# Last-stage weights: four pieces split under the experts, eight in the first token tile, and the experts' zero rows written ahead of their regions

### Which function is being tuned?

```python
# experts: D = 320, F = 1024
e_idx = argmax(x @ w_gate)
for e in range(8):
    mask = e_idx == e
    h = maximum(x[mask] @ w1[e], 0.0)
    out[mask] = gate_w[mask, None] * eom[mask, e, None] * (h @ w2[e])
# last layer: d_model = 320, d_ff = 1536
rms = sqrt(mean(x * x, axis=-1, keepdims=True) + 1e-06)
xn = x / rms * rms_g
g = xn @ w_gate
val = xn @ w_val
result = (g * sigmoid(g) * val) @ w_out
```

### Which lines change?

Four of the twelve pieces are still loaded and split under expert tiles, now tiles 5 to 8. The fifth is loaded near the end of the expert tiles, the others behind it in the last stage, each once the piece before has been split; ScalarE and VectorE do their part in blocks 1 to 8 of the first token tile, three blocks ahead of the block that uses it. A piece now holds the gate and the value columns of one block, which takes five transfers in place of four. The zero rows go to fixed places, ahead of each region, three before the first expert tile's rows are loaded and six after; each region starts behind them, and a tile that would read past its region's last row starts earlier and takes rows that were done before, or zeros. The expert tiles' results are therefore stored in falling order of rows, so that what is right overwrites what is not.

```diff
+EARLY = 4
+FIRST_PIECE = 5
+AHEAD = 3
+ZERO_FIRST = 3
...
-        gv_raw = sb("gv_raw", [P, KB, WCOLS], F32, ge)
+        gv_raw = sb("gv_raw", [P, KB, 2, P], F32, ge)
...
             def c_load(t):
-                yr = y_sorted[bass.ds(t * TC, TC), :].rearrange("(s p) n -> p s n", p=P)
+                yr = y_sorted[bass.ds((NTC - 1 - t) * TC + TE, TC), :].rearrange("(s p) n -> p s n", p=P)
...
-            for n in range(TE // TS):
-                sp.dma_start(x_by_expert[IDLE + n * TS:IDLE + (n + 1) * TS], zero[:]).then_inc(zero_rows, 16)
+            def zero_ahead(e):
+                sp.dma_start(x_by_expert[e * RS:e * RS + TE, :].rearrange("(s p) n -> p s n", p=P),
+                             zero[:].unsqueeze(1).to_broadcast([P, TE // P, XW])).then_inc(zero_rows, 16)
+            for e in range(ZERO_FIRST):
+                zero_ahead(e)
             for g in range(FIRST_PICK + 1):
                 rows_scattered(g)
             x_load(0, TE, row)
+            for e in range(ZERO_FIRST, E + 1):
+                zero_ahead(e)
...
-            sp.wait_ge(cnt_table, 1)
-            for e in range(E):
-                n_e = sp.value_load(cnti[0:1, e:e + 1], min_val=0, max_val=NTOK)
-                sp.dma_start(x_by_expert[bass.ds(n_e + e * RS, TE), :].rearrange("(s p) n -> p s n", p=P),
-                             zero[:].unsqueeze(1).to_broadcast([P, TE // P, XW])).then_inc(zero_rows, 16)
...
                 wait(sp, wlast_lo, 3 * n)
                 sp.sem_inc(sync_turn, 1)
-                c = bass.ds(n * WCOLS, WCOLS)
-                sp.dma_start(gv_raw[:, 0:2], wgv[0:2 * P, c].rearrange("(k p) n -> p k n", p=P)).then_inc(wlast_in, 16)
+                for v in range(2):
+                    c = bass.ds(v * F2 + n * P, P)
+                    sp.dma_start(gv_raw[:, 0:2, v], wgv[0:2 * P, c].rearrange("(k p) n -> p k n", p=P)).then_inc(wlast_in, 16)
                 for r in range(2):
-                    sp.dma_start(gv_raw[r * 64:r * 64 + TAIL, 2], wgv[2 * P:DM, c]).then_inc(wlast_in, 16)
+                    sp.dma_start(gv_raw[r * 64:r * 64 + TAIL, 2], columns_of(wgv[2 * P:DM], n)).then_inc(wlast_in, 16)
                 sp.dma_start(out_raw[:], wou[bass.ds(n * P, P), :]).then_inc(wlast_in, 16)
...
+            last_load(EARLY)
             expert_store(NTE - 2, TS)
             expert_store(NTE - 1, TS)
             sp.wait_ge(e_stored, 16 * NTE)
-            with sp.Fori(1, NTC) as t:
+            def next_rows(t):
                 sp.wait_ge(c_idx, t)
                 sp.wait_ge(ct_made, t)
                 sp.sem_inc(sync_turn, 1)
                 c_load(t)
+            last_load(EARLY + 1)
+            next_rows(1)
+            for n in range(EARLY + 2, NPIECE):
+                last_load(n)
+            with sp.Fori(2, NTC) as t:
+                next_rows(t)
...
# VectorE's tables: the last start that stays inside a region, and the row that a tile reads from
+            pair(dve.tensor_scalar(last_row, end, -float(IDLE + TE), None, ALU.add),
+                 dve.tensor_scalar(last_row_half, end, -float(IDLE + TS), None, ALU.add))
...
+            tab(dve.scalar_tensor_tensor(out=by_tile[:, 11], in0=by_tile[:, 10], scalar=float(IDLE), in1=by_tile[:, 4], op0=ALU.add, op1=ALU.min))
+            dve.tensor_copy(rowi[:], by_tile[:, 11]).then_inc(tables_ready, 1)
...
# ScalarE
-            def tile(t, last):
+            def tile(t, last, first=False):
                 for f in range(NF2):
                     sigmoid(t, f)
                     if f:
                         hv_high(t, f - 1)
+                    if first and EARLY <= f + AHEAD < NPIECE:
+                        last_high(f + AHEAD)
                     if f == 7 and not last:
                         root(t + 1)
...
# VectorE
                 for f in range(NF2):
                     silu(t, f)
+                    if first and EARLY <= f + AHEAD < NPIECE:
+                        last_low(f + AHEAD)
                     if f == 2:
                         c_index(t)
...
# TensorE
-            def gate_value(t, f):
+            def gate_value(t, f, first=False):
                 n = NF2 * t + f
+                if first:
+                    pe.wait_ge(wlast_lo, 3 * f + 3)
```

More of the change, by code:

```diff
@@ L129, in build @@
         tiles_begun = sb("tiles_begun", [P, NTE * E], F32)
-        by_expert = sb("by_expert", [P, 22, E], F32)
+        by_expert = sb("by_expert", [P, 24, E], F32)
         picking = sb("picking", [P, 5 + NPICK, E], F32)
@@ L134, in build @@
         pick_row = sb("pick_row", [P, NPICK], I32)
-        by_tile = sb("by_tile", [P, 10, NTE], F32)
+        by_tile = sb("by_tile", [P, 12, NTE], F32)
         zero = sb("zero", [P, XW], F32)
@@ L139, in build @@
         expi = sb("expi", [P, NTE], I32)
-        cnti = sb("cnti", [P, E], I32)
         stori = sb("stori", [P, NTE], I32)
@@ L300, in build @@
         meta_moved = sem("meta_moved")
-        cnt_table = sem("cnt_table")
         tables_ready = sem("tables_ready")
@@ L360, in of_width, with columns_of, last_columns @@
             return x.rearrange("p (a t) -> p a t", a=2)[:, :, 0:w]
+        def columns_of(w, n):
+            return w.rearrange("k (v f q) -> k v f q", v=2, q=P)[:, :, bass.ds(n, 1)].rearrange("k v f q -> k v (f q)")
+        def last_columns(w, n):
+            return w.rearrange("p k (v f q) -> p k v f q", v=2, q=P)[:, :, :, bass.ds(n, 1)].rearrange("p k v f q -> p k v (f q)")
         def by_parity(w):
@@ L551, in _ @@
             row = row_of(2)
-            sp.wait_ge(zero_rows, 16 * (E + TE // TS))
+            sp.wait_ge(zero_rows, 16 * (E + 1))
             rows_scattered(NC - 1)
@@ L561, in last_load @@
                 sp.sem_inc(sync_turn, 1)
-                c = bass.ds(n * WCOLS, WCOLS)
-                sp.dma_start(gv_raw[:, 0:2], wgv[0:2 * P, c].rearrange("(k p) n -> p k n", p=P)).then_inc(wlast_in, 16)
+                for v in range(2):
+                    c = bass.ds(v * F2 + n * P, P)
+                    sp.dma_start(gv_raw[:, 0:2, v], wgv[0:2 * P, c].rearrange("(k p) n -> p k n", p=P)).then_inc(wlast_in, 16)
                 for r in range(2):
-                    sp.dma_start(gv_raw[r * 64:r * 64 + TAIL, 2], wgv[2 * P:DM, c]).then_inc(wlast_in, 16)
+                    sp.dma_start(gv_raw[r * 64:r * 64 + TAIL, 2], columns_of(wgv[2 * P:DM], n)).then_inc(wlast_in, 16)
                 sp.dma_start(out_raw[:], wou[bass.ds(n * P, P), :]).then_inc(wlast_in, 16)
-            expert_store(0, TE, 0)
-            last_load(0)
+            expert_store(0, TE, NTOK)
             expert_loads(3, TE)
-            expert_store(1, TE, TE)
-            last_load(1)
+            expert_store(1, TE, NTOK - TE)
             sp.wait_ge(store_rows, 1)
-            with sp.Fori(4, NFULL) as j:
+            with sp.Fori(4, FIRST_PIECE + 1) as j:
                 expert_loads(j, TE)
                 expert_store(j - 2, TE)
-                last_load(j - 2)
+            with sp.Fori(FIRST_PIECE + 1, FIRST_PIECE + 1 + EARLY) as j:
+                expert_loads(j, TE)
+                expert_store(j - 2, TE)
+                last_load(j - FIRST_PIECE - 1)
+            with sp.Fori(FIRST_PIECE + 1 + EARLY, NFULL) as j:
+                expert_loads(j, TE)
+                expert_store(j - 2, TE)
             for j in range(NFULL, NFULL + 2):
@@ L643, in constants @@
                                    pattern=[[1, P]], channel_multiplier=-1).then_inc(const_made, 1)
-                for t, pattern, base in ((earlier_first[:], [[-1, E]], E), (region_start[:], [[RS, E]], 0),
+                for t, pattern, base in ((earlier_first[:], [[-1, E]], E), (region_start[:], [[RS, E]], TE),
                                          (unit_start[:], [[0, E], [TS, NK]], 0),
@@ L898, in last_high @@
             def last_high(n):
-                act.wait_ge(wlast_in, 64 * n + 64)
-                nc.scalar.activation(w_gv_hi[:, :, bass.ds(n * WCOLS, WCOLS)], gv_raw[:], ACT.Copy).then_inc(wlast_hi, 1)
+                act.wait_ge(wlast_in, 80 * n + 80)
+                nc.scalar.activation(last_columns(w_gv_hi, n), gv_raw[:], ACT.Copy).then_inc(wlast_hi, 1)
                 nc.scalar.activation(w_out_hi[:, bass.ds(n, 1)].rearrange("p f n -> p (f n)"), out_raw[:], ACT.Copy).then_inc(wlast_hi, 1)
@@ L919, in _ @@
             e_step(0)
[L920 to L924, removed]
+            with act.Fori(1, FIRST_PIECE) as j:
+                e_step(j)
+            with act.Fori(FIRST_PIECE, FIRST_PIECE + EARLY) as j:
+                e_step(j, piece=j - FIRST_PIECE)
+            with act.Fori(FIRST_PIECE + EARLY, NFULL - 1) as j:
+                e_step(j)
+            e_step(NFULL - 1, w_next=TS)
+            e_step(NFULL, TS, TS)
             def root(t):
@@ L972, in tile @@
                 o_copy(t, last)
-            tile(0, False)
+            tile(0, False, True)
             with act.Fori(1, NTC - 1) as t:
@@ L1292, in _ @@
```

(39 more changed lines are left out.)

### What did one profiled run look like?

One profiled execution on the slowest core, in us unless ns is written; L12 is line 12 of the kernel. 1 busy time (PEld: TensorE's weight loads), 2 busy tenths in 40 slices (PEclk: granted clock), 3 DMA queues, 4 the chain that ended last, 5 costly groups with the idle time before them and its releaser, 6 DMA issues.

```text
span 852.1 us, 18327 instructions
## 1 busy us (share of the span) xinstructions
PE 815.3 (96%) x6220; PEld 732.3 (86%) x6221; DVE 515.3 (60%) x1085; ACT 394.2 (46%) x727; POOL 153.7 (18%) x234
## 2 busy tenths in 40 slices
PE   6999999787999999999989999999999999999994
PEld 3877887677999999999988898888888888888884
DVE  5488888795887877888764353354354354354331
ACT  5555555354777777687742323322323233233221
POOL 3667877520000000000000001001001001001001
PEclk9999999697999999999999999999999999999998
DMA  6677779589999898899911002001000100100000
GB/s 188 161 188 205 218 209 268 163 271 292 303 280 281 253 291 285 248 288 309 310 44 38 1 1 69 1 1 38 30 0 31 37 0 31 37 0 31 1 1 31
DMA packets 74605, 115.72 MB, mean 136 GB/s; under 512 B 10920, under 2 KB 43208, under 8 KB 74552
## 3 DMA queue, kind: packets, MB, share of 16 engines
q1 hardware_dynamic: 71864, 106.37, 42.7%
q0 software_dynamic: 2688, 8.68, 2.8%
HBM read 97.18 MB, written 17.83 MB: 135 GB/s over the span
## 4 chain that ended last, share of the span: by engine, by line
PE 80%; DMA 6%; DVE 4%; issue 3%; SPq 3%; ACT 2%; POOL 1%; DVEq 0%; POOLq 0%; ACTq 0%
PE psum L1582 41%; PE psum L1705 5%; PE psum L1704 5%; PE psum L1703 5%; PE psum L1655 3%; PE psum L1657 3%; PE psum L1656 3%; PE psum L1480 3%; PE psum L1525 2%; PE psum L1501 2%; PE psum L1548 2%; DMA w_raw<-w 2%; PE psum L1495 1%; PE psum L1539 1%; PE psum L1574 1%
## 5 line engine op out<-in xcount | busy, mean ns | idle before, releaser
L1438 DVE TENSOR_TENSOR gated_lo<-gated,gated_hi 128x512 fp32r<-128x512 f32 x72 | 49.9, 692 | 182.2 <-ACT gated_hi L942 182.2
L937 ACT ACTIVATE sigm_sb<-psum 128x512 f32<-128x512 f32 x72 | 43.1, 598 | 251.3 <-PE psum L1582 251.3
L1582 PE MATMUL psum<-nT_hi,w_gv_hi 128*128 128x512 f32 x432 | 122.8, 393 | 1.8 <-DVE nT_lo L1425 1.8
L1582 PE MATMUL psum<-nT_lo,w_gv_hi 128*128 128x512 f32 x432 | 122.5, 392 | 0.0
L1582 PEld LDWEIGHTS psum<-nT_lo,w_gv_hi 128*128 128x128 f32 x432 | 81.5, 189 | 18.0
L767 POOL DMA_INDIRECT out<-out_rows,slot_idx x24 | 23.3, 969 | 389.7 <-ACT out_rows L951 384.2
L1582 PEld LDWEIGHTS psum<-nT_hi,w_gv_hi 128*128 128x128 f32 x432 | 79.0, 189 | 14.6 <-issue 2.1
L1582 PE MATMUL psum<-nT_hi,w_gv_lo 128*128 128x512 f32 x288 | 89.1, 391 | 0.0
L1703 PE MATMUL psum<-w_out_hi,gated_hi 128*128 128x320 f32 x288 | 89.1, 309 | 0.0
L1705 PE MATMUL psum<-w_out_hi,gated_lo 128*128 128x320 f32 x288 | 89.0, 309 | 0.0
L1704 PE MATMUL psum<-w_out_lo,gated_hi 128*128 128x320 f32 x288 | 88.9, 309 | 0.0
(11 more groups left out here) (226 smaller groups left out, 1581.4 us busy)
## 6 DMA issues: line engine op xcount, KB each, us to landing
w_raw<-w SPq DMA_DIRECT2D x38, 640.0 KB, 6.0
w_raw<-w SPq DMA_DIRECT2D x38, 512.0 KB, 4.6
w_raw<-w SPq DMA_DIRECT2D x76, 128.0 KB, 4.9
kv_tok<-tok SPq DMA_DIRECT2D x24, 324.0 KB, 6.0
qk_sb<-qk SPq DMA_DIRECT2D x48, 160.0 KB
x_tile<-x_by_expert SPq DMA_DIRECT2D x12, 386.0 KB, 3.2
y_sorted<-y_tile SPq DMA_DIRECT2D x12, 323.0 KB, 5.2
og_tok<-o_tok SPq DMA_DIRECT2D x24, 160.0 KB, 6.9
```

The lines of the kernel that those rows point to most:

```text
L937: nc.scalar.activation(sigm_sb[f % 2][:], bank[2 * (f % 2)][:], ACT.Sigmoid).then_inc(sig_ready, 1)
L1438: dve.tensor_tensor(gated_lo[f % 4][:], gated[f % 2][:], gated_hi[f % 4][:].bitcast(F32), ALU.subtract).then_inc(hv_lo, 1)
L1582: m = mm(dst, w, x, start=(n == 0), stop=(n == len(terms) - 1))
```

### What were the times without the change?

| what | value |
|---|---|
| time, median of 3 runs | 854.25 us (853.2 to 856.1) |
| profiled execution | 854.07 us, span 852.1 us |
| TensorE busy | 815.3 us, 96% of the span |
| VectorE, ScalarE, GpSimd busy | 60%, 46%, 18% of the span |
| sigmoid (L937), low half (L1438), mean of one | 598 ns, 692 ns |
| high half (L942), mean of one | 625 ns |
| copies of a piece's `out_raw`: high (L902), low (L1366) | 466 ns, 493 ns |

### What happened to the run time?

The kernel now needs 3.1% more time.

The changed kernel takes 883.75 us (882.81 to 884.27, 4 runs) against 854.46 us before (853.2 to 856.1, 4 runs): 1.031 times the time, 95% interval 1.028 to 1.035. The profiled execution has a span of 881.1 us against 852.1.

The account below looks back on a forecast made before the run. TensorE was taken to bound the last stage, one block every 5.4 us. 854 - 9 (zero rows 6, half tiles 3) + 34 (rounds 31, table load and next rows 3) = 879 us; predicted 878 us, range 861 to 892.

Parts of the forecast that it names:

- The cause: First token tile: seven pieces pass one by one through the single raw buffer in a closed loop; seven rounds lose 36 us.
- The size of a round: First token tile: issues, landing, ScalarE's and VectorE's operations and hand-offs add up to 10.6 us a round, against 5.4.
- TensorE's lead: First token tile: TensorE runs ahead of the low half by some 5 us, so 31 of 36 us lost remain.
- The zero rows: Before the third expert tile: removing eight zero-row transfers ends TensorE's 4.6 us wait and the lower clock after it; gain 6 us.
- The pieces under the expert tiles: Two pieces sat on the path at the first half tiles, 3 us; under the full tiles pieces cost TensorE nothing.
- The sum: Whole kernel: 854 - 9 + 34 = 879 us, the 34 being 31 for the rounds and 3 for table load and rows.
- the long rounds: First token tile: the square root's table load in block 7 and the next rows' transfer ahead of one piece add 3 us.

### Why was the prediction right, and which of its terms were off?

The forecast was 878 us, slower; measured were 883.75 us, 29.3 more than before. The direction and its cause held; the terms were off in both directions.

**The cause.** Seven of the eight late pieces of weights go through one raw buffer in the first token tile. A piece is loaded only when VectorE has split the one before, and VectorE's split stands behind ScalarE's sigmoid and high half, which stand behind ScalarE's copy of the piece that is loading. This loop takes 9.2 to 12.2 us a piece, where a block of products (gate and value of 128 hidden columns, then a projection) takes TensorE 5.4 us. By the starts of VectorE's low parts the seven rounds took 523.20 - 452.58 = 70.6 us, against 7 x 5.4 = 37.9: 32.7 us lost. With six of the late pieces in raw buffers of their own, loaded without waiting for a split, the first two token tiles' transposes stood 65.5 us apart in place of 97.8, and the kernel took 851.1 and 849.8 us (the kernel before took 857.3 and 855.7 us beside them). With the loads alone left out and all splits kept it took 851.6 us. With only VectorE's order changed, so that sigmoid and high half fell out of the loop, a plain round was 7.7 us in place of 9.2 and the time 868.4 us.

**The size of a round.** Predicted were 10.6 us for each, added up from whole lengths of issues, landing, copies, sigmoid, high half and low parts. A plain one measured 9.2: the last transfer landed 2.3 to 2.5 us after its issue, not the 3.0 us read under the expert tiles, and neighbouring operations of one engine overlap by about 0.1 us each (the sigmoid of 0.58 us adds 0.48 to the round). The Trainium skill ("DMA: Bandwidth & Descriptors", the section on the anatomy of one DMA) gives about 2.0 us fixed plus the bytes at 436 GB/s, by which I estimate 2.4 us for this transfer's 160 KB. That is fitted to transfers that GpSimd issues; this trace, where SyncE issues them, agrees with its 2.3 to 2.5 us. Three rounds were longer: one of 11.7 us with the second tile's rows in it, the next of 10.0 us, whose last transfer landed after 3.2 us, and one of 12.2 us with two table loads of 1.28 us on ScalarE, for the square root and back. The prediction had put 3 us on these together; they cost 2.5 + 0.8 + 3.0 = 6.3. That each of the seven rounds was 1.4 us shorter than forecast, 10 us in all, hid most of the other errors.

**TensorE's lead.** The step that failed outright: TensorE runs ahead of VectorE's low halves, and the prediction took about 5 us off the loss for that. TensorE's transposes moved by 97.8 - 65.5 = 32.3 us for rounds that lost 32.7, so almost nothing came off. Behind the last split VectorE normalises the next tile's rows, 3.3 us (524.8 to 528.1), and TensorE waits 3.6 us for the product behind that (`silu_sb`). From the last split's start to the next tile's transposes it is 11.8 us, and 12.4 us with the late pieces in their own buffers, where TensorE sets the pace: 0.6 us is all that was caught up. The lead had been counted from TensorE and not from VectorE's list of work.

**The zero rows.** Predicted was a gain of 6 us from writing them ahead of their regions; the trace shows 2.8 us by the twelfth expert tile. What was removed came off: the wait for the third tile's rows, 4.6 us, and the half-rate clock behind it (granted clock 0.50 from 200 to 205 us, the 1.2 GHz level; 1.00, 2.4 GHz, after the change), which is the 2.2 us between the third and the twelfth tile. Three things were given back. The first expert tile's rows come 2.0 us later, as three transfers of zero rows now run beside the last scatters (with all of them behind, these rows were transposed at 157.98 us again). VectorE's tables have become longer and start later, so that TensorE waits 3.7 us in place of 2.8 for low parts made behind them. And the half rate behind that wait, ahead of the third tile, lasts longer: 0.50 from 194 to 198 us and 0.62 from 198 to 200, where it was 0.50 from 192 to 194 and 0.72 from 194 to 196. Making the low parts ahead of the tables, with all zero rows behind the first rows, brought no gain: a wait of 5.9 us for the rows came in their place, and the time was 853.3 us against 850.5 without the move.

**The pieces under the expert tiles.** Predicted was a gain of 3 us at the first half tiles (expert tiles of 128 rows), since two pieces sat on the path there. Measured is none: from the twelfth expert tile to the first token tile 99.6 us before and 100.7 after, and 100.4 with all twelve pieces put back. An operation that lies on the chain of waits is worth its length only if no other chain of nearly the same length lies behind it; here the chain after the change runs through two of the experts' own weight loads in that stretch, 5.9 and 6.5 us from issue to landing. With all pieces back under the expert tiles and the zero rows as changed the kernel took 853.9 and 853.1 us (0.995 and 0.997 of the kernel before), so none of the 29 us is owed to the zero rows, the tables or the pieces' new form.

**The sum.** Predicted -9 + 34 = +25; by the trace +2.0 - 2.6 - 2.2 + 1.1 = -1.7 up to the first token tile, +30.6 in it and +0.2 behind it, which is +29.1 for 29.0 between the spans. The 30.6 are less than the 32.3 because the trace of before holds 1.6 us of half-rate products at that tile's start. That 878 came within 6 us is in part luck: the rounds were forecast 10 us too long, and against that stood 7 us of gains that did not come, 5 us of lead and 3 us in the long rounds.

### What carries over to other kernels?

The splitting work that was moved under idle engines cost nothing here; each load through the one buffer cost a whole round of load, copy and split, and engines in program order put other operations into that round. So add up the round across all queues and compare it with the block it must hide in: here 9.2 us against 5.4. The Trainium skill ("Trainium Kernel Development and Optimization", Best Practices) says to double-buffer so that transfers overlap computing. The runs agree, but with a second buffer the first token tile took 72.6 us (97.8 with one, 65.5 with the loads left out), and only with one load also moved ahead of another wait in SyncE's order did it take the 65.5 us.

### What did the runs show that was not expected?

TensorE's clock falls behind short waits in some executions and not in others. After the same wait of 1.8 us at the start of the first token tile it fell in the kernel before and stayed in all twelve other traces, among them that of the kernel with all pieces under the expert tiles (columns of the busy time by stretch: stretch, its length, busy us of PE, PEld, DVE, ACT and POOL, granted clock, DMA share, GB/s):

```profile
444.00:446.00 2.00, 2.00 (x7) 1.56 (x6) 0.00 (x0) 0.13 (x2) 0.00 (x0) 0.57 0.18 63
446.00:450.00 4.00, 4.00 (x15) 3.21 (x15) 1.38 (x2) 0.59 (x1) 0.00 (x0) 0.79 0.01 4
```

And there:

```profile
444.00:446.00 2.00, 2.00 (x10) 1.62 (x10) 0.00 (x0) 0.88 (x2) 0.00 (x0) 1.00 0.23 83
446.00:450.00 4.00, 4.00 (x19) 3.31 (x18) 1.38 (x2) 0.97 (x2) 0.00 (x0) 1.00 0.01 4
```

The fall cost 1.6 us (67.2 us between the first two token tiles' transposes in place of 65.5). In the profiled execution of the kernel without the seven loads it fell in the last half tiles, around a wait of 2.1 us and with TensorE busy 3.69 of 5 us before it, and held for over 10 us:

```profile
410.00:415.00 5.00, 3.69 (x30) 3.43 (x28) 1.71 (x2) 2.78 (x6) 0.00 (x0) 1.00 1.05 253
415.00:420.00 5.00, 4.20 (x21) 4.23 (x22) 4.91 (x10) 4.48 (x7) 0.69 (x2) 0.69 1.06 352
420.00:425.00 5.00, 5.00 (x26) 5.00 (x25) 2.28 (x6) 2.15 (x5) 0.02 (x1) 0.50 1.04 234
```

That execution took 859.7 us against a median of 851.6, and it took 111.0 us from the twelfth expert tile to the first token tile in place of 100.4. The Trainium skill ("TensorE: Matmul & The Clock Gate", the part on the clock gate) says that the clock is gated to half by how busy the engine has been. The rows agree as to the half rate: 26 products in the last 5 us of these where 48 ran in the kernel with all pieces under the expert tiles.

Second, the time up to the first expert rows moved by 4 us between profiled executions of the same code: 159.9 us in one and 163.8 us in the other of the kernel with own raw buffers, with a mean granted clock of 0.93 and 0.83 in the first 50 us. All thirteen traces fall in these two groups. With three transfers of zero rows ahead of the first rows, the first expert tile's transposes start at 159.5 to 159.9 us in the five traces with a clock of 0.90 or 0.93, and at 162.9 to 163.8 in the five with 0.83. In the three kernels without them (the one before, and the two with all zero rows behind the first rows) they start at 157.8 and 158.0, and at 161.1 in the one trace with 0.83. So the three transfers cost about 2 us at either clock, and positions in two traces can be compared only where that clock is alike; otherwise compare lengths of stretches. What makes an execution start in one group or the other stays open.
